# Loading the first expert's first matrix behind the last attention unit, and splitting it later

## The edit

SyncE asks for w1 of expert 0 in four loads of 512 KB, behind the last unit's loads and ahead of w2, instead of in eight of 256 KB between the loads of the units. ScalarE rounds no piece in the last unit. It rounds pieces 0 to 3 behind the copies of chunks 7, 12, 17 and 22, pieces 4 and 5 behind the last chunk, and pieces 6 and 7 behind `keep_row`. GpSimd prepares its constants first, then takes the low parts 0 to 3, the table `row_iota`, and the low parts 4 to 7. The waits for the columns that the high parts overwrite stand one piece earlier for two of the pieces.

```diff
-            def load_first_w1(c, half):
-                n = F // 2
-                at = WCOLS + c * F + half * n
-                sp.dma_start(w_ring[:, at:at + n].bitcast(F32), w1v[0, :, c, half * n:(half + 1) * n]
-                             ).then_inc(s_first_in, 16)
+            def load_first_w1(c):
+                at = WCOLS + c * F
+                sp.dma_start(w_ring[:, at:at + F].bitcast(F32), w1v[0, :, c, :]).then_inc(s_first_in, 16)
...
             for kk in range(2, UNITS // 2):
                 two_units(kk)
-                if kk < 2 + KD:
-                    load_first_w1(kk - 2, 0)
-                else:
-                    load_first_w1(2 * kk - 4 - 2 * KD, 1)
-                    load_first_w1(2 * kk - 3 - 2 * KD, 1)
...
             load_v_win(UNITS - 1, 1)
+            for c in range(KD):
+                load_first_w1(c)
             load_first_w2()
...
-            first_lo(0)
-            first_lo(1)
             split_opool(UNITS - 1)
             constants()
-            for i in range(2, FPIECES):
+            for i in range(FPIECES // 2):
                 first_lo(i)
             nc.gpsimd.iota(row_iota[:], ...).then_inc(s_rows, 1)
+            for i in range(FPIECES // 2, FPIECES):
+                first_lo(i)
...
-                    act.wait_ge(s_first_in, 16 * 2 * KD)
+                    act.wait_ge(s_first_in, 16 * KD)
...
-                elif i == 3:
+                elif i == 2:
                     act.wait_ge(s_vpool, UNITS)
                     act.wait_ge(s_pooled, 2 * UNITS)
-                elif i == 6:
+                elif i == 5:
                     act.wait_ge(s_onear, UNITS)
...
-                else:
-                    first_hi(0)
                 exp_pool(u)
-                if not t:
-                    first_hi(1)
...
-                if not t:
-                    first_hi(2)
                 near_out(u)
...
-                if k == 1:
-                    first_hi(3)
-                elif k in (4, 8, 12, 16):
-                    first_hi(k // 4 + 3)
+                if k in (7, 12, 17, 22):
+                    first_hi((k - 7) // 5)
+            for i in range(FPIECES // 2, FPIECES // 2 + 2):
+                first_hi(i)
             act.wait_ge(s_cent, 1)
             nc.scalar.activation(expo, e_buf, ACT.Exp)
             act.wait_ge(s_grow, 2)
             nc.scalar.activation(keep_row, ..., ACT.Relu)
+            for i in range(FPIECES // 2 + 2, FPIECES):
+                first_hi(i)
             act.wait_ge(s_in_tile, 1)
```

## The computation

```python
x = attn(q, k, v)                  # 4 x 8 heads x 576 x 64: pooled (by 4) attention, repeated, plus attention of |i-j| < 4
logits = x @ w_gate                # x as 2304 tokens x 512; 8 experts
local  = sigmoid(x @ w_local)
for b in range(B):                 # prev_e carries along the sequence
    for s in range(S):
        e = argmax(logits[b, s]) if s == 0 or local[b, s] < 0.5 else prev_e
        prev_e = e
        p = softmax(logits[b, s])
        out[b, s] = p[e] * (relu(x[b, s] @ w1[e]) @ w2[e])   # w1[e] 512 x 1024, w2[e] 1024 x 512
```

## Where the time went without the edit

| | before |
|---|---|
| median of 3 runs | 458.53 us (456.4 to 462.69) |
| the profiled execution's own time | 463.65 us |
| its span | 461.9 us |
| TensorE (PE) busy | 428.9 us, 93% |
| VectorE (DVE) busy | 305.2 us, 66% |
| GpSimd (POOL) busy | 295.7 us, 64% |
| ScalarE (ACT) busy | 229.0 us, 50% |
| bytes moved by DMA | 92.26 MB, mean 200 GB/s |

### Its profile

One profiled execution on the slowest core, in us unless ns is written; L12 is line 12 of the kernel. 1 busy time (PEld: TensorE's weight loads), 2 busy tenths in 40 slices (PEclk: granted clock), 3 DMA queues, 4 the chain that ended last, 5 costly groups with the idle time before them and its releaser, 6 DMA issues.

```text
span 461.9 us, 13601 instructions
## 1 busy us (share of the span) xinstructions
PE 428.9 (93%) x3910; PEld 336.3 (73%) x3911; DVE 305.2 (66%) x510; ACT 229.0 (50%) x399; POOL 295.7 (64%) x321
## 2 busy tenths in 40 slices
PE   7999999999979988899898998999799899999993
PEld 3888887887857554688586886888588587888882
DVE  5678877887866776876381881883585487865550
ACT  3777767786766331254442742461371647444220
POOL 7878676876689305887655575587477537786411
PEclk9999999999998989999999999999999899999998
DMA  8989998999596582459469467948949789585430
GB/s 168 191 160 180 174 194 166 187 195 198 99 281 143 139 326 85 131 167 312 148 198 338 168 220 243 294 138 290 282 152 320 275 240 332 160 260 158 137 112 32
DMA packets 104266, 92.26 MB, mean 200 GB/s; under 512 B 49430, under 2 KB 82774, under 8 KB 104216
## 3 DMA queue, kind: packets, MB, share of 16 engines
q1 hardware_dynamic: 91864, 68.34, 57.5%
q0 software_dynamic: 5728, 11.30, 7.8%
q10 hardware_dynamic: 6624, 12.06, 7.2%
HBM read 70.15 MB, written 22.82 MB: 201 GB/s over the span
## 4 chain that ended last, share of the span: by engine, by line
PE 31%; issue 15%; DVE 14%; SPq 13%; DMA 8%; another core or an unknown queue 8%; DVEq 6%; ACT 3%; ACTq 2%; POOL 0%; POOLq 0%
PE psum L1704 16%; SPq L366 3%; DVE h_raw L1309 3%; DMA early<-k 3%; DVEq L1288 3%; DVE w_ring L1283 3%; SPq L393 3%; PE psum L1406 2%; PE psum L1424 2%; DMA w_ring<-moe_w 2%; SPq L387 2%; PE psum L1590 2%; SPq L370 2%; PE psum L1601 2%
## 5 line engine op out<-in xcount | busy, mean ns | idle before, releaser
L741 POOL DMA_INDIRECT tile_bufs<-x_rows,from_part x96 | 118.6, 1235 | 56.9 <-DVE x_raw L1297 27.8
L1704 PE MATMUL psum<-w_ring,xg_t 128*128 x552 | 135.4, 397 | 8.3 <-issue 7.5
L1704 PE MATMUL psum<-w_ring,h_t 128*128 x552 | 132.3, 394 | 4.0 <-issue 3.1
L1704 PEld LDWEIGHTS psum<-w_ring,xg_t 128*128 128x128 f32 x552 | 103.9, 190 | 36.6 <-issue 15.3
L1704 PEld LDWEIGHTS psum<-w_ring,h_t 128*128 128x128 f32 x552 | 103.2, 188 | 30.2 <-issue 8.4
L1283 DVE TENSOR_TENSOR w_ring<-w_ring (+1 forms) x28 | 63.4, 2291 | 26.3 <-issue 20.5
L747 POOL DMA_INDIRECT out<-tile_bufs,to_row x23 | 27.1, 1179 | 40.9 <-DVE tile_bufs L1324 36.0
L967 ACT CAST h_t<-h_raw 128x512 fp32r<-128x512 f32 x46 | 27.1, 620 | 52.6 <-DVE h_raw L1309 43.9
L1324 DVE TENSOR_SCALAR tile_bufs<-psum,slot_w 128x512 f32<-128x512 f32 x23 | 17.2, 749 | 38.3 <-remote 25.6
L1316 DVE TENSOR_TENSOR h_t<-h_raw,h_t 128x512 fp32r<-128x512 f32 x46 | 29.0, 671 | 14.7 <-issue 11.2
L919 ACT CAST w_ring<-w_ring (+1 forms) x14 | 26.6, 1909 | 23.5 <-issue 23.5
(11 more groups left out here) (187 smaller groups left out, 648.8 us busy)
## 6 DMA issues: line engine op xcount, KB each, us to landing
w_ring<-moe_w SPq DMA_DIRECT2D x28, 1024.0 KB
h_rows<-tile_bufs ACTq DMA_DIRECT2D x24, 256.0 KB
h_rows<-h_part ACTq DMA_DIRECT2D x22, 256.0 KB
early<-q SPq DMA_DIRECT2D x32, 144.0 KB, 4.2
early<-k SPq DMA_DIRECT2D x32, 144.0 KB, 4.5
early<-v SPq DMA_DIRECT2D x16, 288.0 KB
x_rows<-early SPq DMA_DIRECT2D x48, 96.0 KB, 2.6
early<-v SPq DMA_DIRECT2D x32, 120.0 KB
```

The source lines that it names most:

```text
L741: pool.indirect_dma_start(xg[:, t % 2, s * 128:(s + 1) * 128], None, x_parts[:, :], bass.IndirectOffsetOnAxis(from_part[:, t, s:s + 1], 0) ...
L1704: ins = mm(bank[b][:, :], rows, w_ring[:, bass.ds(at + (off + c * width + n * 512), 512)], start=(c == 0 and k == 0), stop=(c == chunks - ...
```

## Expected

It took the units to run at one period and TensorE to set much of the chunks' pace; 458.5 - 1.5 (units' loads) - 2 (roundings) + 0.5 (meeting and GpSimd) = 455.5 us, 8 in 10 between 452 and 459.5 us.

## On the chip

Change in run time: +1.2%.

| | before | after |
|---|---|---|
| median of 10 runs each | 461.37 us | 465.52 us |
| ratio to the kernel before | | 1.0119, 95% interval 1.0066 to 1.0172 |
| span of the profiled execution | 461.9 us | 467.6 us |
| TensorE (PE) busy | 428.9 us | 432.5 us |
| VectorE (DVE) busy | 305.2 us | 310.8 us |

The kernel became slower by 1.2%, where 0.7% faster was forecast. VectorE has the same 510 instructions and is busy 5.6 us longer. That is the first hint: some of its instructions take longer.

A forecast was written before the change was run, and what follows sets the result against it.

The forecast's parts named there:

- mostly off the path: Four late low parts of 2.4 us on GpSimd end near 166 us, before the first gather at 175.04 us.
- GpSimd beside VectorE's chain: Before the first gather: GpSimd's late work beside VectorE costs something, sharing 0.5 us with the possible meeting of loads and gather.
- The units' loads: Attention units up to about 128 us: first-matrix loads stretch six unit pairs by 1.5 us, which the change removes.
- The roundings in the last unit and the logits: Roundings of pieces 2 and 4 ahead of needed copies, plus a 1.10 us wait: 3.2 us, 2 counted visible.
- The loads that might meet the first gather: Next expert's loads, behind the stores of x, slip 2 us and meet an earlier gather; shares 0.5 us with GpSimd.
- The strongest way to a loss: Late 2 MB push stores and next weights back some 6 us; first gather lands 4 us later, giving 461 us.

## Looking back

### Why the prediction was wrong

**The cause of the loss: GpSimd's last four low parts run beside VectorE's chain that chooses the experts, and VectorE's operations with two inputs in SBUF do not get on until the GpSimd operation that runs is over.** (A low part is a weight less its rounded value, one GpSimd operation of 2.4 us for each piece of 1,024 columns.) In the changed kernel four such operations took 0.84, 2.38, 1.33 and 2.46 us in place of 0.36, 0.36, 0.56 and 0.51 us: 5.2 us more ahead of the first gather, which came 2.86 us later than before. With these low parts left out, the ratio to the kernel before fell from 1.0119 to 0.9985. With all pieces rounded among the logits and all low parts ahead of the chain, everything computed and the late loads kept, it was 0.9981. With the kernel before made to hold only its last four low parts until the chain begins, it was 1.0251, from two runs (1.0131 to 1.0371). The Trainium skill, "SBUF — State Buffer", section "Who interferes with whom", says that a VectorE instruction with two SBUF inputs contends with a GpSimd instruction that reads SBUF, and not with one that only writes it. The same page of the Trainium skill, section "Summary: rules for kernel authors", says that in such a pair the second to issue is blocked until the first has finished. The traces agree, with 2.38 us for an operation of 0.36 us, and with 0.36 us for the same operation beside GpSimd's writing of the row table.

**The step that failed** is that the four low parts which the change puts late on GpSimd are "mostly off the path", with 0.5 us counted for them and for a meeting of loads together. The prediction named GpSimd beside VectorE's chain, but gave it no size of its own; it asked only whether GpSimd would be done before the first gather. It was: GpSimd was idle for 9.5 us ahead of its gather even after the change. The free time of an engine was taken for free, and the neighbour's chain in the same stretch was not looked at: it is a run of dependent VectorE operations, several with both inputs in SBUF. The term was 5.2 us in place of 0.5, and that turned a gain into a loss. It is not the whole difference: with the hold-up gone the ratio was 0.998, where the forecast is 0.993. Of the 10.0 us between the forecast of 455.5 us and the measured 465.52 us another 2.8 are the base: the forecast started from 458.53 us, the median of three runs, and ten runs of the kernel before gave 461.37 us.

**The units' loads: right in kind, too small.** The prediction estimated that the loads of the first matrix stretch the units' periods by 1.5 us in all. The last unit started at 117.55 us in place of 120.90 us, 3.35 us earlier; the longest period went from 8.13 to 7.11 us. The estimate kept the 7.47 us of an early pair as the floor, which the later pairs undercut.

**The roundings in the last unit and the logits: the size came out, mostly not for the reason given.** The prediction counted 2 us of 3.2: two roundings that stand ahead of copies, and a wait of 1.10 us for the second matrix. From the start of the last unit to the last fold of the logits the kernel before took 36.9 us. With the change's roundings and the late low parts left out it took 34.9 us with the first matrix asked for early, and 35.2 us with it asked for late. But the kernel before with its last four low parts held, which rounds every piece at the old places, took 35.05 us too, and a kernel with all eight roundings among the logits 34.6 us. What these lack is the wait for the second matrix. In the kernel before it left TensorE idle for 1.42 us, and behind it the granted clock was 0.50 from 139 to 141 us and 0.82 to 0.83 in the 2 us on either side. The roundings in the last unit cost nothing that shows: with them the third chunk's copy came 10.30 us after the unit's start, without them 10.42 us. So, as far as single traces show, nearly all of the 2 us is the wait and the lower clock behind it; the prediction had the wait in its sum, but not the clock, and that the sum hit the size is in part luck. The changed kernel's own profiled execution took 38.7 us, because TensorE stood still for 1.5 us and then had a granted clock of 0.51 for 6 us. That stall was not seen at this length in other traces with late loads (0.24 us in one, none in another, and none where the loads were held until it was over), so it is no fixed cost of the change; where it comes from stays open.

**The loads that might meet the first gather: not in the changed kernel, but where its hold-up is gone and its loads stay late.** The strongest way to a loss that the prediction named had them pushed back by some 6 us. They started at 159.3 us, earlier than the 162.1 us of before, and from the gather to the first product it took 5.2 us, against 5.0. The late gather kept the two apart. With the late low parts left out, the gather came at 169.5 us and the same way took 5.8 us; with all low parts ahead of the chain it came at 168.5 us and took 7.5 us, with the DMA engines at a busy share of 1.04 and 1.06 in the 4 us from the gather on. When a test held the first expert's loads back by another 8 us, it took 9.2 us, at a ratio 0.6% above that of the same kernel without the hold. So the meeting that the prediction feared is real, and its price there is up to 2.6 us without any hold.

**The sum of the traces up to the first gather** closes: 1.5 us ahead at the last fold of the logits, 5.2 us lost to GpSimd, and 0.9 us of that hidden, since in the kernel before the product that turns the row masks into row numbers had to wait 0.9 us longer for TensorE's warm-up products (products whose result nothing uses). That makes 2.8 us; the gather started 2.86 us later. The rest of the 5.7 us between the two spans arises among the experts' tiles, where the changed kernel's trace has some 14 us at the lower clock and the trace of before 6 us (summed over stretches of 1 us).

**What stays open:** with the hold-up removed, the first gather came 5.5 to 6.5 us earlier than in the trace of before, yet the time fell by only 0.2%, with an interval of about half a per cent on either side. The meeting with the loads takes part of it: the first product started only 4.7 and 3.9 us earlier. From the first gather to the end the profiled executions took anything between 287 and 299 us, with stalls of TensorE of 1.4 to 5.3 us late among the tiles and 6 to 25 us at the lower clock, the least in the shortest (287 us, the kernel before) and the most in the longest (299 us, the loads held back). No run isolated what decides their number, so the 0.2% is explained only in part.

### What to carry to other kernels

Before work is moved to GpSimd's idle time, look at what VectorE does in the same stretch: a chain of operations with both inputs in SBUF pays for each GpSimd operation that reads SBUF with up to its whole length, here 2.4 us for an operation of 0.36 us. Put such work ahead of the chain, which was measured here, or beside reductions and operations that read one tensor from PSUM, whose rows kept their times; when it has to stay, short pieces should bound what one operation can lose (not tried here). And ask of an idle engine not only when its next own task starts, but which engine beside it slows down when it works. Look as well at what an earlier start meets: with the hold-up gone, the gather ran into the next expert's loads.

### What the runs showed of the hardware

- The hold-up is by whole instructions: with four GpSimd operations of 2.4 us in a row, four VectorE operations took 2.15, 2.38, 1.82 and 2.26 us, even the last two on only 24 columns (0.20 and 0.24 us alone). Reductions (0.35 us) and an operation that reads one of its tensors from PSUM (0.42 us) kept their times.
- GpSimd itself lost almost nothing: its pairs took 4.76 and 4.89 us beside VectorE, against 4.69 us for the first pair of the kernel before.
- A stall of 1.5 us on TensorE was followed by 6 us at a granted clock of 0.51, and an idle time of 1.42 us by 3.4 us at the lower clock: the stretch at the lower clock was longer than the stall.
- A gather beside 1 MB weight loads takes longer: TensorE had its rows 3.6 and 3.8 us behind its start when the DMA engines were nearly idle (busy share 0.08 and 0.04 in the first 2 us), and 6.2 us when they were full (1.04).
